# Attention, dense and routed expert layers on one core: the down products of an expert step cut in two halves around the next transposes

## The diff under test

The down product of step s - 1 is cut by the contracted index into two halves of 12 matmuls, each with all three part products; the hidden transposes of step s stand between them. Each half waits for its own half of h_lo. The results go by turns to two banks, psO[2] and psM. ScalarE's copy of a half of h_hi waits for the matching half of the down product before. VectorE makes the first half of h_lo ahead of y and the second behind it. GpSimd has a drain in each turn of the token listing and in each step between the fetch of rows and the store.

```diff
-    psY = psO[2]
+    psY = [psO[2], psM]
...
+        nc.gpsimd.drain()
         with pool.Fori(0, NBLK - 1) as i:
             list_tokens(i)
+            nc.gpsimd.drain()
...
             if at(s, 1):
                 list_tokens(LAST)
+            nc.gpsimd.drain()
             if not at(s, 0):
                 put(s - 1, 1 - r, s * 2 + 3)
...
-        def down(s):
+        def down(s, r, n):
             half = pe.value_load(table_i[0:1, HALF, bass.ds(s, 1)], min_val=0, max_val=1)
-            pe.wait_ge(ht_lo, s * 2 + 2)
-            pe.wait_ge(lo2, (s + 1) * PIECES)
-            if not at(s, 0):
-                pe.wait_ge(y_done, s)
-            i = 0
-            for h, w in ((h_hi, w2_hi), (h_hi, w2_lo), (h_lo, w2_hi)):
-                for k in range(NF2):
-                    mm = nc.tensor.matmul(psY[:, :], h[:, k, :], half_of(w, half, k, slice(None)), start=(i == 0), stop=(i == PARTS * NF2 - 1))
-                    i += 1
+            pe.wait_ge(ht_lo, s * 2 + n + 1)
+            if n == 0:
+                pe.wait_ge(lo2, (s + 1) * PIECES)
+                if at(s, 1):
+
+                    pe.wait_ge(slots_done, NBLK)
+                if not before(s, 2):
+                    pe.wait_ge(y_done, s - 1)
+            for i, (h, w) in enumerate(((h_hi, w2_hi), (h_hi, w2_lo), (h_lo, w2_hi))):
+                for k in range(n * NF2 // 2, (n + 1) * NF2 // 2):
+                    mm = nc.tensor.matmul(psY[r][:, :], h[:, k, :], half_of(w, half, k, slice(None)),
+                                          start=(i == 0 and k == 0), stop=(i == PARTS - 1 and k == NF2 - 1))
             mm.then_inc(down_done, 1)
...
             transpose_row(s + 1, 1 - r)
-            down(s - 1)
+            down(s - 1, 1 - r, 0)
             transpose_h(s)
+            down(s - 1, 1 - r, 1)
...
-        steps_loop(pe, step, lambda s, r: down(s - 1))
+
+
+        def last(s, r):
+            for n in range(2):
+                down(s - 1, 1 - r, n)
+
+        steps_loop(pe, step, last)
...
-                    act.wait_ge(down_done, s - 1)
+                    act.wait_ge(down_done, (s - 1) * 2)
...
                 if not at(s, 0):
-                    act.wait_ge(down_done, s)
+                    act.wait_ge(down_done, s * 2 - 1 + n)
...
         def finish(s, r):
-            dve.wait_ge(down_done, s + 1)
+            dve.wait_ge(down_done, s * 2 + 2)
...
-            nc.vector.tensor_scalar(y[:, r, :], psY[:, :], gate_now[:, :], None, ALU.mult).then_inc(y_done, 1)
+            nc.vector.tensor_scalar(y[:, r, :], psY[r][:, :], gate_now[:, :], None, ALU.mult).then_inc(y_done, 1)
...
             split2(s)
-            if not at(s, 0):
-                dve.wait_ge(gate_moved, s)
-                finish(s - 1, 1 - r)
             for n in range(2):
+                if n == 1 and not at(s, 0):
+                    dve.wait_ge(gate_moved, s)
+                    finish(s - 1, 1 - r)
                 dve.wait_ge(ht_hi, s * 2 + n + 1)
```

## The computation

```python
x = attention(q, k, v, w_phi)                 # 2304 tokens x 512
xn = x / sqrt(mean(x * x) + 1e-6) * rms_g
x = (silu(xn @ w_gate) * (xn @ w_val)) @ w_out      # 512 -> 1536 -> 512
e_idx = argmax(x @ router + modality_bias[modality_id])
gate_w = softmax(...)[e_idx]
for e in range(8):                            # F = 1024
    h = maximum(x[mask_e] @ w1[e], 0.0)       # 512 -> 1024
    out[mask_e] = gate_w[mask_e] * (h @ w2[e])      # 1024 -> 512
```

## Baseline

| | before |
|---|---|
| median of 3 runs | 989.12 us (986.48 to 991.32) |
| profiled execution, its own time | 991.8 us |
| its span | 990.1 us |
| mean granted TensorE clock | 0.987 |
| TensorE matmul busy | 962.6 us (97% of the span) |
| VectorE busy | 484.8 us (49%) |
| ScalarE busy | 362.0 us (37%) |
| GpSimd busy | 124.4 us (13%) |

### Its profile

One profiled execution on the slowest core, in us unless ns is written; L12 is line 12 of the kernel. 1 busy time (PEld: TensorE's weight loads), 2 busy tenths in 40 slices (PEclk: granted clock), 3 DMA queues, 4 the chain that ended last, 5 costly groups with the idle time before them and its releaser, 6 DMA issues. The chain is left out here.

```text
span 990.1 us, 18365 instructions
## 1 busy us (share of the span) xinstructions
PE 962.6 (97%) x5812; PEld 881.8 (89%) x5813; DVE 484.8 (49%) x1165; ACT 362.0 (37%) x575; POOL 124.4 (13%) x168
## 2 busy tenths in 40 slices
PE   5999999999999999999999999999999999999994
PEld 5999999999999999999999999999978888888883
DVE  4565665556434374274274364464465444445421
ACT  3464655546423313313213312312252333335320
POOL 6860000000000001001001000000213112112110
PEclk8999999999999999999999999999989999999998
DMA  9852324210321002002002001000332513453310
GB/s 222 206 150 67 84 73 98 74 43 23 113 85 55 22 1 65 0 0 64 0 0 64 0 0 64 1 1 33 113 134 63 193 39 127 148 182 130 119 46 20
DMA packets 87067, 72.27 MB, mean 73 GB/s; under 512 B 66012, under 2 KB 66272, under 8 KB 87017
## 3 DMA queue, kind: packets, MB, share of 16 engines
q1 hardware_dynamic: 81800, 54.79, 19.6%
q0 software_dynamic: 5216, 16.84, 5.3%
HBM read 126.52 MB, written 14.82 MB: 143 GB/s over the span
## 5 line engine op out<-in xcount | busy, mean ns | idle before, releaser
L1286 ACT ACTIVATE silu<-psG 128x384 f32<-128x384 f32 x72 | 35.4, 492 | 259.5 <-PE psV L1066 259.5
L1433 DVE TENSOR_TENSOR hid<-psV,silu 128x384 f32<-128x384 f32 x72 | 40.1, 557 | 175.4 <-ACT silu L1286 175.4
L1066 PE MATMUL psG<-xT_hi,first_chunks 128*128 128x384 f32 x576 | 124.8, 338 | 0.1
L1066 PEld LDWEIGHTS psG<-xT_hi,first_chunks 128*128 128x128 f32 x576 | 103.0, 188 | 5.0 <-issue 0.2
L1066 PE MATMUL psV<-xT_hi,last_chunks 128*128 128x384 f32 x432 | 98.8, 337 | 0.0
L1082 PE MATMUL psO<-wo_hi,hT_hi 128*128 128x512 f32 x216 | 85.3, 395 | 0.0
L1082 PE MATMUL psO<-wo_hi,hT_lo 128*128 128x512 f32 x216 | 85.3, 395 | 0.0
L1082 PE MATMUL psO<-wo_lo,hT_hi 128*128 128x512 f32 x216 | 84.7, 392 | 0.0
L1066 PEld LDWEIGHTS psV<-xT_hi,last_chunks 128*128 128x128 f32 x432 | 77.9, 188 | 0.0
L980 POOL DMA_INDIRECT token_list<-token_i,slot_i x18 | 17.5, 975 | 436.2 <-DVE slot_i L1485 432.5
L558 DVE TENSOR_TENSOR phi<-psP,mx 128x512 f32<-128x512 f32 (+1 forms) x80 | 49.4, 635 | 39.7 <-PE psKV L368 29.8
(11 more groups left out here) (240 smaller groups left out, 1897.0 us busy)
## 6 DMA issues: line engine op xcount, KB each, us to landing
raw_weights<-in_moe_w_dram SPq DMA_DIRECT2D x42, 2048.0 KB
routed_rows<-x SPq DMA_DIRECT2D x6, 774.0 KB, 4.4
row_tile<-attn_rows SPq DMA_DIRECT2D x6, 768.0 KB, 5.6
k_nat<-in_k_dram SPq DMA_DIRECT2D x16, 256.0 KB, 3.3
v_one<-in_v_dram SPq DMA_DIRECT2D x16, 256.0 KB, 4.0
q_nat<-in_q_dram SPq DMA_DIRECT2D x16, 256.0 KB, 3.2
attn_rows<-x_out SPq DMA_DIRECT2D x16, 256.0 KB, 2.2
stage<-in_moe_w_gate_dram POOLq DMA_DIRECT2D x8, 384.0 KB, 4.9
```

The source lines that it names most:

```text
L1066: mm = nc.tensor.matmul(bank[:, 0:BLK], w[k][:, f * P:(f + 1) * P], x[:, k, :], start=(n == 0), stop=(n == PARTS * KT - 1))
L1286: nc.scalar.activation(silu[:, f % 2, :], psG[f % 2][:, 0:BLK], ACT.Silu).then_inc(silu_done, 1)
L1433: nc.vector.tensor_tensor(hid[:, f % 2, :], psV[f % 2][:, 0:BLK], silu[:, f % 2, :], ALU.mult).then_inc(hid_done, 1)
```

## Forecast, written ahead of the run

TensorE was taken as the bound in the expert steps, so only the end gains: 989.1 less 1.9 for the wait, plus 0.3 for seams, gives 987.5 us, with a range of 984.0 to 991.5.

## On the chip

Run time went down by 0.65%.

| | before | after |
|---|---|---|
| median of 13 runs each, in turn | 988.5 us | 982.58 us |
| ratio, with 95% interval | | 0.9935 (0.9914 to 0.9957) |
| profiled execution, its own time | 991.8 us | 982.39 us |
| its span | 990.1 us | 980.6 us |
| mean granted TensorE clock | 0.987 | 0.991 |

A forecast was written before the change was run, and what follows sets the result against it.

The forecast's parts named there:

- TensorE is the bound in the expert steps: Expert steps: TensorE busy 40.00 of 40 us from 840 to 880 us, later waiting once, 1.9 us on h_lo.
- splitting the down product gives nothing inside the stream: Expert steps: 24 down matmuls cut into 12 and 12 gain nothing, can only add a wait; none found due.
- the last down product no longer waits for the low parts of its input: Kernel's end: previous step's down work fills TensorE's wait for h_hi and h_lo, 1.85 us; 1.9 taken off the sum.
- The 0.3 us set aside for seams: Term added to the sum for small seams: 0.3 us.
- the rival by which two more seams in each of 20 steps cost up to 8 us: Expert steps: register reread and two seams at 0.2 us each, 8 us, so 995 us; slower by over 0.5% had 0.07.
- The step that failed: GpSimd's drains in the change: claimed to fall in time in which it waits anyway; no term in the sum.

## Review

### Why the prediction missed the size

The measured ratio is 0.9935 (988.5 us before, 982.58 after), 6.4 us less (4.2 to 8.5), for a forecast of 1.6 us less and no change beyond 0.5%. The main cause of the measured outcome is not TensorE's new order. It is the drain with which GpSimd closes the program: it took 6.28 us before and takes 0.22 us now, because GpSimd's new drains in the steps have already worked off what its 76 transfers leave, at 0.082 us each. The new order gives a smaller part, some 2.4 us by the traces.

- That TensorE is the bound in the expert steps, and that splitting the down product gives nothing inside the stream, was right: from 840 to 880 us it is busy 40.00 of 40 us in both kernels, and a step takes 12.43 us before and 12.41 after.
- That the last down product no longer waits for the low parts of its input, 1.85 us, was right: the wait is gone in the trace after the change, and also where the new order was put in with no drains at all. That kernel took 986.53 us where the one before took 989.14, a ratio of 0.9966 (0.9942 to 0.9990), which holds the 1.85 us but is too wide to confirm its size. The traces have it a little larger: from the last row transposes to the last y it is 15.05 us before and 12.85 after, 2.2 us less. Where the 0.35 us beyond the wait come from was not traced.
- The 0.3 us set aside for seams, and the rival by which two more seams in each of 20 steps cost up to 8 us, had no part: the trace after shows no issue wait on the down products at all (the one of 0.2 us is missing from two of the four traces with the old order too, so it belongs to the single execution), and the steps became 0.01 us shorter each.
- The step that failed is that the drains were put at nothing, because "GpSimd's drains fall in time in which it waits anyway". They do: with the new order a step takes 12.41 us with them and without them. But that asks only what a drain costs where it stands, and not what it takes away elsewhere. The sum then stopped at the last down product; what stood behind the last store, 10.0 us in the profile before, was carried over as if it were fixed. Its largest part was the 6.28 us drain, which a question for the source line of the program's end would have shown. The missing term is 6.06 us.

Three runs isolate that term. The drains put into the kernel before, with nothing else changed, made it 979.81 us, a ratio of 0.9903 (0.9871 to 0.9936), with the closing drain at 0.22 us and the wait on the low parts still there. A single drain in the kernel before, just ahead of the last store, beside TensorE's last down product, made it 980.28 us, 0.9924 (0.9894 to 0.9955): it took 6.60 us itself and left 0.14 us for the end. With the new order alone the closing drain stayed at 6.28 us, as before. And a single drain ahead of the expert steps, with 43 of the 76 transfers still to come, left a closing drain of 3.58 us, so what the drain costs is a backlog that grows with the transfers.

The two profiled executions differ by 9.5 us, of which the trace places 6.1 behind the start of the last store and 3.4 ahead of it. Of the 3.4 us, 2.2 are the shorter end, which repeats: 15.05, 15.11 and 15.04 us in the kernel before, with the drains alone and with one early drain, and 12.85 and 12.86 us in the two kernels with the new order. Another 0.2 us come from 15 steps of 12.41 us in place of 12.43. The remaining 1.0 us is not shown to be the change's; the two executions got different clocks where the steps begin, which cost the one before 1.6 us. The two parts of the change, 6.06 us and about 2.4 us for the order, add to 8.5 us, at the upper end of the interval of the whole change; with the 1.85 us wait alone it is 7.9. Why the drains alone measured 9.6 us (6.3 to 12.8) and not 6 stays open.

### What to carry to other kernels

Read the profile to its very end: the time from the last store's start to the end of the span is part of the kernel, and the instructions of the program's last line say what fills it. Where GpSimd issues many transfers, let it drain once while another engine is the bound, late but early enough to be over before its last store is due; here one drain did what 26 did, 980.28 us against 979.81. When a change adds an instruction in idle time, ask also which later work it does in advance.

### What the runs showed of the hardware

- The drain of GpSimd that closes the program costs 0.06 us and 0.082 us for each transfer that GpSimd has issued since its last drain, though those have landed: 0.142 us for 1 transfer, 3.581 for 43, 6.279 for 76. The drains of ScalarE, VectorE and SyncE at the same place took 8 to 17 ns, and TensorE's 8 ns in five traces and 1.47 us in the one with one late drain. The Trainium skill, VectorE: DVE Perf Modes, section The DRAIN you can't avoid, tells of drains at a program's begin and end of about 12 ns on all five engines. On ScalarE, VectorE and SyncE the traces agree; on GpSimd the measurement decides, 6279 ns.
- A drain right behind an indirect transfer is longer than the backlog: those in the steps, with one row fetch just issued, took at least 3.6 us (the fetches landed in 3.9 us in the median), and those behind three token lists about 10 us. The one ahead of the expert steps, behind two row fetches, took 8.44 us where its 33 transfers alone would come to 2.8 us, an estimate by the line above. That it waits there for the landing fits these numbers and wasn't tested. The scattered stores show 1.00 us in GpSimd's own row and land 2.8 us from issue. The Trainium skill, Perfetto Trace Analysis, section DMA Instruction — SWDGE (GPSIMD), says that the profiler ends such an instruction when its descriptors are written and not when the data has moved, and the trace agrees.
- TensorE's granted clock fell from 2.4 to 1.2 GHz once more when the expert steps began, behind a stretch with small products and short waits of 0.4 and 0.2 us. Before, then after:

```profile
core 0: us, PE busy (x) PEld busy (x) DVE busy (x) ACT busy (x) POOL busy (x), PEclk, DMA share, GB/s
720.00:730.00 10.00, 9.26 (x60) 7.58 (x60) 6.82 (x8) 5.88 (x11) 1.45 (x3) 0.97 0.42 140
730.00:740.00 10.00, 10.00 (x38) 8.29 (x39) 6.08 (x17) 4.88 (x9) 1.94 (x2) 0.69 0.32 108
```

```profile
720.00:730.00 10.00, 9.25 (x58) 7.40 (x57) 6.82 (x9) 5.85 (x10) 1.16 (x2) 1.00 0.55 191
730.00:740.00 10.00, 10.00 (x48) 8.55 (x48) 7.18 (x19) 6.42 (x10) 2.09 (x2) 0.83 0.30 102
```

TensorE got 0.69 of the full clock there in one execution and 0.83 in the other, and from one row transposes to the next it took 14.20 us (725.01 to 739.21) in the one and 12.59 us (726.09 to 738.68) in the other, 1.6 us less. The kernel with one late drain differs from the kernel before only in its last step; it got 0.83 there and took 12.60 us. So two single traces can differ by such an amount without any change.
- The clock can fall at the end too, and need not. Behind TensorE's wait of 1.9 us ahead of the last down product the granted clock stayed 1.00 in the kernel before. In the trace with one late drain it fell, mostly to the level of 1.2 GHz, and the first 16 matmuls of that product took 5.38 us in place of 3.83 (the same columns):

```profile
974.00:976.00 2.00, 2.00 (x7) 1.56 (x6) 0.00 (x0) 0.00 (x0) 0.00 (x0) 0.54 0.10 41
976.00:978.00 2.00, 2.00 (x7) 1.56 (x6) 0.00 (x0) 0.00 (x0) 0.00 (x0) 0.61 0.00 0
```
